# One kernel for three chained layers on one core: the narrow product of the first MLP taken once for two units with 512 moving columns, and new call orders from the fourth turn on

## The chip, the core and the metric

One Trainium2 chip, one of its cores. The metric is the device time in microseconds of one execution of the program, median of several runs. The engines are named as in the profile: PE (TensorE matmul), PEld (its weight loads), DVE (VectorE), ACT (ScalarE), POOL (GpSimd) and SP (SyncE, which here only issues DMAs).

## What is computed

```python
# layer 1: a recurrence over 768 steps, 4 batches x 8 heads, head size 48
for t in range(S):
    cur = einsum('bhd,bhe->bhde', u[None] * kt, vt)
    y[:, :, t] = einsum('bhd,bhde->bhe', rt, state + cur)
    state = wt[:, :, :, None] * state + einsum('bhd,bhe->bhde', kt, vt)
x = y.transpose(0, 2, 1, 3).reshape(3072, 384)
# layer 2 (first MLP): 384 -> 1024 -> 384
h = x @ w_in
solu = h * softmax(h)
x = layer_norm(solu) * g_ln @ w_out
# layer 3 (second MLP): 384 -> 2048 -> 384
r = maximum(x @ w2_in, 0)
return (r * r) @ w2_out
```

Everything is float32. The products of the two MLPs are made of three products of rounded parts (high x high, high x low, low x high), so that a "9-matmul" call is three slices of 128 rows times three terms.

## The kernel before

The 768 steps are cut into 12 units of 64 steps; a unit holds 256 tokens (4 batches x 64 steps). Two units make a block of 512 tokens. The three layers are pipelined over turns: in turn n the recurrence ("attention") works on unit n, the first MLP on unit n-1, and the second MLP on an earlier block, eight of its 16 hidden slices in each turn. Turns 0 to 2 are written out; after them `block_turns(m)` runs five times with two turns each (m = 0 to 4). The second MLP of the last block runs alone at the end.

Each engine runs its calls in order, and the order in a turn is written out by hand in tables: `PE_AT`, `DVE_AT`, `ACT_AT`, `POOL_AT`, `SP_AT`, one entry for each turn, a number for each call. Entries 0 to 2 are the first three turns, entries 3 and 4 the two turns of m = 0, entries 5 and 6 the two turns of every later m (`min(3 + 2 * m, 5) + turn`), so these two run four times each. Below, "first turns" are those of entries 3 and 5, "second turns" those of entries 4 and 6. All engines meet only through semaphores: an instruction at the head of an engine's queue that waits holds all behind it.

The calls on PE, with their lines:

- attention: `bonus` L522, `level` L547 and L551 (six levels, each in two halves), `k_natural` L562, `read_state` L574, `output` L587, `state_step` L598. `level(u, 0, h)` waits for the state that DVE's `add_state` (L860) makes out of `state_step` of the unit before.
- first MLP: `hidden1` L617 (four calls of nine matmuls with 512 columns), `ln_transpose` L631 (two calls of eight transposes), `narrow1` L648 (three calls d = 0, 1, 2 of 24 matmuls, 8 slices x 3 terms, with the 256 columns of one unit).
- second MLP: `up` L667 and `down` L684, nine matmuls with 512 columns each (in block 0, and in part of its calls, 256).

Between them stand ACT's `right_halves`, `place`, `take_level5`, `take_k`, `relu` (a relu and a square), `ln_high`, `take_narrow` and `y_high`, DVE's `row_max` L873, `gate` L878, `normalise` L900, `ln_low` L908, `square` L924 and L928, `bonus_product` L779 and `carry` L839, and POOL's carries of k (L1291). ACT's helper gives all its instructions line L1056, so they are told apart by tiles.

The output of a unit's attention is copied into `x_t` by ACT and DVE, and then `repack` on SP (L405) sends six small DMAs that move rows inside `x_t`; `x_high` and `x_low` split the result, and `hidden1` of the next turn reads it.

The second MLP's weights are split once into high and low parts by the `piece` calls, kept in HBM (`keep_piece`, L426, `split_w<-w`) and read back four slots ahead by `load_w2` (L434, `w<-split_w`, 768 KB each), which waits until the `down` that used the slot is over, and for the first read of a slice until the keep has landed.

`narrow1` writes the two banks `flex[:, 2]` and `flex[:, 3]`, which `hidden1` and `ln_transpose` use too; `take_narrow` empties them into `y_new`, and `y_high`, `y_low` split that for `up` of the next block.

Of the kernel before, what the change touches and what calls it, by code (L numbers as in the profile page):

```python
# [6 lines left out]
F32R = mybir.dt.float32r  # L7
# [5 lines left out]
P = 128  # L13
# [4 lines left out]
G = 2  # L18
# [13 lines left out]
KD = DM // P  # L32
# [33 lines left out]
    {"level": ((1, 0), (4, 6), (10, 12), (11, 13), (15, 14), (16, 17)), "bonus": (5, 3), "k_natural": 19, "output": 22, "state": 26, "read_state": 21,  # L66
     "hidden1": ((2, 7), (8, 9)), "ln": (18, 20), "narrow": (23, 24, 25)},
    {"level": ((4, 8), (10, 11), (16, 20), (17, 23), (21, 26), (22, 27)), "bonus": (3, 2), "k_natural": 31, "output": 34, "state": 37, "read_state":
     33, "hidden1": ((1, 5), (14, 15)), "ln": (30, 35), "narrow": (38, 39, 40), "up": (0, 6, 9, 13, 19, 24, 28, 36), "down": (-1, 7, 12, 18, 25, 29,
     32, 41)},  # L70
    {"level": ((3, 8), (5, 9), (12, 13), (14, 15), (21, 23), (22, 24)), "bonus": (4, 10), "k_natural": 31, "output": 34, "state": 37, "read_state":
     33, "hidden1": ((1, 6), (17, 18)), "ln": (29, 36), "narrow": (39, 40, 41), "up": (2, 7, 11, 20, 25, 28, 30, 38), "down": (0, 16, 19, 26, 27, 32,
     35, 42)},
    {"level": ((4, 2), (9, 3), (13, 14), (16, 15), (23, 21), (24, 22)), "bonus": (8, 5), "k_natural": 31, "output": 34, "state": 38, "read_state": 33,
     "hidden1": ((7, 11), (19, 20)), "ln": (30, 36), "narrow": (39, 40, 41), "up": (0, 6, 12, 18, 25, 28, 32, 37), "down": (1, 10, 17, 26, 27, 29, 35,
     42)},
    {"level": ((1, 2), (6, 11), (10, 14), (16, 15), (23, 22), (24, 25)), "bonus": (5, 7), "k_natural": 31, "output": 34, "state": 38, "read_state":
     33, "hidden1": ((4, 9), (18, 19)), "ln": (27, 35), "narrow": (39, 41, 42), "up": (3, 8, 12, 21, 26, 29, 32, 37), "down": (0, 13, 17, 20, 28, 30,
     36, 40)},
    {"level": ((1, 0), (5, 3), (9, 10), (12, 11), (19, 21), (20, 22)), "bonus": (6, 4), "k_natural": 30, "output": 33, "state": 41, "read_state": 32,  # L80
     "hidden1": ((7, 8), (17, 18)), "ln": (28, 36), "narrow": (38, 39, 40), "up": (2, 14, 16, 24, 26, 29, 34, 37), "down": (13, 15, 23, 25, 27, 31,
     35, 42)},
]
DVE_AT = [
    {"bonus": (0, 3), "carry": ((1, 5), (4, 7), (6, 10), (11, 15), (16, 18), (23, 33)), "w_products": 2, "scores": ((9, 13), (12, 19), (14, 21), (17,
     22), (20, 24)), "output": 30, "state": 32, "x_low": 34, "piece": {0: 25, 1: 26, 2: 27, 3: 28, 4: 29, 5: 31}, "masks": 8},
    {"bonus": (1, 0), "carry": ((3, 2), (6, 5), (10, 8), (16, 11), (20, 24), (34, 33)), "w_products": 4, "scores": ((13, 14), (15, 17), (21, 22), (26,
     25), (27, 30)), "output": 37, "state": 42, "x_low": 40, "max": (12, 18), "gate": (19, 28), "variance": (23, 31), "normalise": (29, 32), "ln_low":
     (35, 36), "y_low": 41, "piece": {6: 7, 7: 9, 8: 38, 9: 39}},
# [3 lines left out]
    {"bonus": (3, 0), "carry": ((4, 2), (7, 8), (10, 12), (18, 19), (27, 28), (43, 42)), "w_products": 5, "scores": ((9, 15), (14, 16), (20, 26), (22,  # L93
     30), (33, 35)), "output": 48, "state": 52, "x_low": 51, "max": (13, 31), "gate": (21, 37), "variance": (36, 41), "normalise": (38, 45), "ln_low":
     (44, 49), "square": (17, 23, 29, 34, 40, 47, 50, 53), "piece": {16: 1, 17: 6, 18: 11, 19: 24, 20: 25, 21: 32, 22: 39, 23: 46}},
    {"bonus": (0, 3), "carry": ((2, 4), (6, 5), (7, 8), (12, 10), (19, 15), (36, 32)), "w_products": 1, "scores": ((14, 11), (16, 13), (23, 22), (27,
     24), (30, 29)), "output": 40, "state": 43, "x_low": 45, "max": (18, 28), "gate": (20, 34), "variance": (25, 37), "normalise": (31, 39), "ln_low":
     (38, 41), "square": (9, 17, 21, 26, 33, 35, 42, 44), "y_low": 46},
    {"bonus": (1, 0), "carry": ((3, 2), (6, 5), (11, 12), (22, 17), (27, 26), (38, 36)), "w_products": 4, "scores": ((7, 13), (9, 14), (20, 18), (23,
     21), (31, 34)), "output": 41, "state": 45, "x_low": 46, "max": (15, 28), "gate": (19, 30), "variance": (25, 33), "normalise": (29, 39), "ln_low":  # L100
     (37, 43), "square": (10, 16, 24, 32, 35, 40, 42, 44), "take_block": 8},
    {"bonus": (2, 0), "carry": ((3, 1), (6, 5), (9, 8), (19, 13), (24, 18), (34, 30)), "w_products": 4, "scores": ((7, 10), (11, 12), (20, 17), (23,
     21), (28, 29)), "output": 40, "state": 45, "x_low": 46, "max": (14, 26), "gate": (16, 31), "variance": (25, 35), "normalise": (32, 36), "ln_low":
     (39, 41), "square": (15, 22, 27, 33, 37, 38, 42, 43), "y_low": 44},
]
ACT_AT = [
    {"side": ((0, 2), (7, 11), (14, 18)), "right": ((1, 6), (5, 9), (10, 12), (13, 15), (16, 17)), "place": (19, 21), "level5": (20, 22), "k_natural":
# [73 lines left out]


def diagonal_taken(u):

    return u * (IN_BK + 1) + 2


def build(nc, rT, rO, kT, wT, vN, uT, win, wout, gcol, w2in, w2out, scratch, out):
    with ExitStack() as ctx:
        def sb(name, shape, dt=F32):  # L190
            return ctx.enter_context(nc.sbuf_tensor(name, shape, dt))

        def sem(name):
# [1224 lines left out]
```

## Time and profile before

| | |
|---|---|
| median of 3 runs | 794.59 us (794.21, 794.59, 800.29) |
| the profiled execution: its own time | 796.15 us |
| its span, first to last instruction | 794.4 us, 25802 instructions |
| PE busy | 749.0 us, 94% |
| PEld busy | 636.6 us, 80% |
| DVE, ACT, POOL busy | 494.4 (62%), 445.0 (56%), 155.4 us (20%) |
| mean granted TensorE clock | 0.991 of full speed |

The profiled execution lies 1.56 us above the median, and 1.75 us of its time lie outside the span. Matmuls are pipelined and their ends are modelled in the profile, so that one matmul's shown duration is longer than the time from its start to the next one's start.

### The profile page before, as it was taken

How to read it: one execution, taken by the hardware profiler on the slowest of the kernel's cores; microseconds unless marked ns; L12 is line 12 of the kernel's file. 1: busy time of each engine (PE TensorE's matmuls, PEld its weight loads, DVE VectorE, ACT ScalarE, POOL GpSimd, SP SyncE). 2: the span in 40 equal slices, each digit the busy share in tenths (PEclk: the TensorE clock that was granted, in tenths of full speed). 3: DMA queues.
4: the chain of work that ended last, by engine and by line, in shares of the span. 5: the costliest groups of instructions: out<-in, count | busy, mean ns of one | idle time of the engine just before them, and what ended most of it. 6: DMA issues, size and time to landing. Idle time of an engine off the chain costs nothing.

```text
span 794.4 us, 25802 instructions
## 1 busy us (share of the span) xinstructions
PE 749.0 (94%) x10624; PEld 636.6 (80%) x10624; DVE 494.4 (62%) x1075; ACT 445.0 (56%) x967; POOL 155.4 (20%) x242
## 2 busy tenths in 40 slices
PE   2659999999899999999999999999999999999997
PEld 2549788789798888888788888788888889888886
DVE  6795986876558657647747646855745852543333
ACT  5786876765556746644745645664654762433322
POOL 5342140231311312211412220312320310000000
PEclk9988999999999999999999999999999999999999
DMA  6605725945443551742542443534254333344652
GB/s 178 215 23 197 255 73 198 340 175 204 176 144 124 200 204 50 234 144 89 200 153 100 166 173 127 194 116 144 98 197 145 120 122 126 119 159 142 213 189 93
DMA packets 34021, 125.54 MB, mean 158 GB/s; under 512 B 5104, under 2 KB 10608, under 8 KB 33904
## 3 DMA queue, kind: packets, MB, share of 16 engines
q1 hardware_dynamic: 33264, 123.13, 44.2%
q8 instruction: 85, 1.39, 0.7%
q10 hardware_dynamic: 640, 0.75, 0.3%
q14 instruction: 32, 0.26, 0.1%
HBM read 105.39 MB, written 17.30 MB: 154 GB/s over the span
## 4 chain that ended last, share of the span: by engine, by line
PE 76%; DMA 7%; DVE 7%; issue 4%; ACT 3%; SPq 3%; DVEq 0%; ACTq 0%
PE hid L667 23%; PE acc L684 22%; PE flex L648 11%; PE flex L617 8%; PE flex L547 4%; DMA w<-split_w 3%; PE flex L631 2%; PE flex L587 1%; PE flex L574 1%; DMA split_w<-w 1%; PE flex L562 1%; DVE r_t L839 1%; ACT r_right L1056 1%; SPq L405 1%; DVE ruk L779 1%
## 5 line engine op out<-in xcount | busy, mean ns | idle before, releaser
L667 PE MATMUL hid<-y_hi,w 128*128 128x512 f32 (+1 forms) x624 | 202.5, 382 | 4.9 <-DMA w<-split_w 3.6
L684 PE MATMUL acc<-g_hi,w 128*128 128x512 f32 (+1 forms) x624 | 200.1, 380 | 2.0 <-DVE g_lo L928 1.5
L1291 POOL TENSOR_TENSOR k_t<-k_t,w_up 128x256 f32<-128x256 f32 x120 | 85.6, 728 | 297.3 <-PE flex L547 254.2
L924 DVE TENSOR_TENSOR act<-act 128x512 f32<-128x512 f32 (+1 forms) x104 | 69.4, 667 | 114.9 <-ACT g_hi L1056 114.7
L667 PEld LDWEIGHTS hid<-y_hi,w 128*128 128x128 f32 x624 | 115.2, 188 | 28.6 <-DMA w<-split_w 4.9
L684 PEld LDWEIGHTS acc<-g_hi,w 128*128 128x128 f32 x624 | 115.2, 189 | 24.2 <-issue 2.2
L1056 ACT ACTIVATE r_right<-r_t 64x256 f32<-64x256 f32 x240 | 100.1, 417 | 35.1 <-DVE r_t L839 31.7
L684 PE MATMUL acc<-g_lo,w 128*128 128x512 f32 (+1 forms) x312 | 116.8, 374 | 0.0
L667 PE MATMUL hid<-y_lo,w 128*128 128x512 f32 (+1 forms) x312 | 116.7, 374 | 0.0
L1056 ACT ACTIVATE act<-hid 128x512 f32<-128x512 f32 (+1 forms) x104 | 58.6, 564 | 100.4 <-PE hid L667 99.9
L648 PE MATMUL flex<-ln_hi,out_hi 128*128 128x256 f32 x288 | 82.0, 285 | 0.5 <-DVE ln_lo L908 0.5
L648 PE MATMUL flex<-ln_lo,out_hi 128*128 128x256 f32 x288 | 81.5, 283 | 0.0
L648 PE MATMUL flex<-ln_hi,out_lo 128*128 128x256 f32 x288 | 81.4, 283 | 0.0
L928 DVE TENSOR_TENSOR g_lo<-act,g_hi 128x512 fp32r<-128x512 f32 (+1 forms) x104 | 70.5, 678 | 3.6
L684 PEld LDWEIGHTS acc<-g_lo,w 128*128 128x128 f32 x312 | 59.0, 189 | 9.3
L667 PEld LDWEIGHTS hid<-y_lo,w 128*128 128x128 f32 x312 | 58.9, 189 | 9.0
L1056 ACT ACTIVATE g_hi<-act 128x512 fp32r<-128x512 f32 (+1 forms) x104 | 62.3, 599 | 3.8 <-PE acc L684 0.5
L1056 ACT ACTIVATE y_new<-flex 128x256 f32<-128x256 f32 x36 | 13.7, 381 | 87.7 <-PE flex L648 87.7
L547 PEld LDWEIGHTS flex<-r_right,k_t 128*32 128x32 f32 x3584 | 40.3, 115 | 27.8 <-issue 15.0
L547 PE MATMUL flex<-r_right,k_t 128*32 128x32 f32 x3584 | 47.3, 203 | 14.4 <-DMA r_right<-in_rO 11.1
L839 DVE TENSOR_TENSOR r_t<-r_t,w_up 128x256 f32<-128x256 f32 x118 | 51.0, 450 | 12.9 <-ACT r_right L1056 12.8
L648 PEld LDWEIGHTS flex<-ln_hi,out_hi 128*128 128x128 f32 x288 | 55.2, 192 | 1.3 <-issue 0.6
(114 smaller groups left out, 1198.6 us busy)
## 6 DMA issues: line engine op xcount, KB each, us to landing
w<-split_w SPq DMA_DIRECT2D x88, 768.0 KB, 4.5
split_w<-w SPq DMA_DIRECT2D x16, 768.0 KB, 5.9
r_t<-in_rT SPq DMA_DIRECT2D x11, 512.0 KB, 5.6
w_t<-in_wT SPq DMA_DIRECT2D x11, 512.0 KB, 5.0
k_t<-in_kT SPq DMA_DIRECT2D x11, 512.0 KB, 6.3
v_n<-in_vN SPq DMA_DIRECT2D x12, 384.0 KB, 3.8
out<-o_stage SPq DMA_DIRECT2D x5, 768.0 KB, 4.5
o_stage<-in_w2in SPq DMA_DIRECT2D x16, 192.0 KB, 3.6
```

The lines of the kernel that those rows point to most:

```text
L405: sp.dma_start(x_t[HALF * i + D:HALF * (i + 1), k, :], x_t[src:src + HALF - D, KD, :]).then_inc(packed[k], 16)
L547: last = mm(score_bank(u, l, h)[block_rows(q % 2 * 2 + n), c:c + BK], left[:, o:o + BK], right[:, :, o // 2:(o + BK) // 2], start=True, st ...
L617: last = mm(h_banks(u, t)[:, f], x[:, k, toks], w[:, k, cols], start=n == 0, stop=n == len(terms) - 1)
L631: last = nc.tensor.transpose(h_banks(u, t)[:, half, n * P:(n + 1) * P], solu[:, t, j * P:(j + 1) * P], ident[:, :])
L648: last = mm(flex[:, MLP1 + d % 2, 0:TOK], w[:, j, rows], x[:, j, :], start=n == 0, stop=n == len(terms) - 1)
L667: last = mm(hid[:, cols], w2[:, step % RING, w, k * P:(k + 1) * P], y[:, k, cols], start=n == 0, stop=n == len(terms) - 1)
L684: last = mm(acc[:, d, cols], w2[:, step % RING, w, rows], gx[:, step % 2, cols], start=j == 0 and n == 0, stop=j == final and n == 2, skip ...
L839: e.tensor_tensor(right, right, left_w, ALU.mult).then_inc(r_ready[h], 1)
L924: e.tensor_tensor(act[:, step % 2, cols], act[:, step % 2, cols], act[:, step % 2, cols], ALU.mult).then_inc(g_ready, 1)
L928: e.tensor_tensor(g_lo[:, step % 2, cols], act[:, step % 2, cols], g_hi[:, step % 2, cols].bitcast(F32), ALU.subtract)\
L1056: return nc.scalar.activation(out_, in_, func, **more)
L1291: e.tensor_tensor(halves(k_t[K_BUF[l + 1]][:, half(h)], l)[:, :, 0, :], left, right_w, ALU.mult).then_inc(k_ready[h], 1)
```

## The change

`narrow1` is still called for units 0 and 1, each with its 256 columns. From unit 2 on it is called only for odd units, with the 512 columns of the unit and the one before it; `ln_hi` and `ln_lo` are made twice as wide (16 KB more for each partition in all) and `ln_high`, `ln_low` write each unit's half. The counts of the semaphores follow (`narrowed`), `hidden1` waits in addition until the transposes of the unit before have been read out of the shared banks, and `y_high` waits for one slice at a time where it waited for all three. A parameter of the program sets the scratch for dynamic DMAs to 1024. The tables keep the orders of turns 0 to 2 (entry 2 of `PE_AT` is renumbered by one, in the same order); entries 3 to 6 of all five tables are new.

```diff
+def narrowed(u):
+    return KD * (u + 1 if u < G else G + (u - 1) // G)
...
-        ln_hi, ln_lo = sb("ln_hi", [P, J1, TOK], F32R), sb("ln_lo", [P, J1, TOK], F32R)
+        ln_hi, ln_lo = sb("ln_hi", [P, J1, BLK], F32R), sb("ln_lo", [P, J1, BLK], F32R)
...
-                    wait(pe, ynew_ready, u * KD)
+                    wait(pe, ynew_ready, narrowed(u - 1))
+                    wait(pe, lnhi_ready, u * 4)
+                    wait(pe, lnlo_ready, u * 4)
...
-                    pe.wait_ge(ynew_ready, u * KD + 1)
-                rows = slice(d * P, (d + 1) * P)
+                    pe.wait_ge(ynew_ready, narrowed(u - 1) + 1)
+                rows, toks = slice(d * P, (d + 1) * P), y_columns(u)
...
-                    last = mm(flex[:, MLP1 + d % 2, 0:TOK], w[:, j, rows], x[:, j, :], start=n == 0, stop=n == len(terms) - 1)
+                    last = mm(flex[:, MLP1 + d % 2, toks], w[:, j, rows], x[:, j, toks], start=n == 0, stop=n == len(terms) - 1)
...
-                for d in range(KD):
+                for d in range(KD if u < G or u % G else 0):
                     if i == at["narrow"][d]:
                         narrow1(u, d)
...
-                a(y_new[:, d, g * TOK:(g + 1) * TOK], flex[:, MLP1 + d % 2, 0:TOK], ACT.Copy).then_inc(ynew_ready, 1)
+                a(y_new[:, d, y_columns(u)], flex[:, MLP1 + d % 2, y_columns(u)], ACT.Copy).then_inc(ynew_ready, 1)
...
-                s.wait_ge(ynew_ready, (n + 1 if n < G else (n - 1 + G - 1) * G) * KD)
                 for d in range(KD):
+                    s.wait_ge(ynew_ready, n * KD + d + 1)
...
-    nc = bacc.Bacc("TRN2", target_bir_lowering=False, num_devices=1)
+    nc = bacc.Bacc("TRN2", target_bir_lowering=False, num_devices=1, dynamic_dma_scratch_size=1024)
```

Of the tables, entries 3 to 6 of `PE_AT` written as orders (h0, h1 the halves of a level; l = `level`, hid = `hidden1`, n = `narrow1`; the order of `up` and `down` calls within a turn is theirs by number):

```
3 before: down0 hid up0 l0h0 bonus0 l1h0 hid up1 l0h1 l1h1 bonus1 up2 l2h0 l2h1 l3h0 l3h1 down1 hid hid down2 up3 l4h0 l5h0 l4h1 l5h1
          up4 down3 down4 up5 ln0 up6 k_natural down5 read_state output down6 ln1 state up7 n0 n1 n2 down7
3 after:  down0 hid up0 l0h1 l0h0 hid up1 bonus0 bonus1 l1h1 l1h0 up2 l2h1 l2h0 l3h1 l3h0 down1 hid up3 down2 hid l4h0 l4h1 l5h0 l5h1
          up4 down3 down4 up5 k_natural down5 read_state output ln0 up6 state ln1 up7 down6 down7
4 before: up0 down0 l0h1 l1h1 l0h0 bonus1 up1 hid bonus0 l1h0 down1 hid up2 l2h0 l2h1 l3h1 l3h0 down2 up3 hid hid l4h1 l5h1 l4h0 l5h0
          up4 down3 down4 up5 down5 ln0 k_natural up6 read_state output down6 ln1 up7 state n0 n1 n2 down7
4 after:  up0 down0 l0h0 bonus0 l0h1 bonus1 l1h1 l1h0 up1 hid hid down1 down2 up2 l2h1 l2h0 l3h0 l3h1 hid hid up3 l4h0 l4h1 l5h0 l5h1
          up4 down3 down4 up5 down5 ln0 k_natural down6 up6 read_state output ln1 up7 state n0 n1 n2 down7
5 before: down0 l0h0 l0h1 up0 hid bonus0 l1h0 bonus1 up1 hid l2h0 l1h1 up2 down1 l2h1 l3h1 l3h0 down2 hid hid down3 up3 l4h1 l4h0 l5h0 l5h1
          up4 ln0 down4 up5 down5 k_natural up6 read_state output ln1 down6 up7 state n0 down7 n1 n2
5 after:  hid up0 l0h0 bonus0 l0h1 l1h0 down0 up1 hid l1h1 bonus1 l2h0 up2 down1 down2 l3h0 l2h1 l3h1 hid hid down3 up3 l4h0 l4h1 l5h1 l5h0
          ln0 up4 down4 up5 down5 k_natural ln1 up6 read_state output up7 down6 state down7
6 before: l0h1 l0h0 up0 l1h1 bonus1 l1h0 bonus0 hid hid l2h0 l2h1 l3h1 l3h0 down0 up1 down1 up2 hid hid l4h0 l5h0 l4h1 l5h1
          down2 up3 down3 up4 down4 ln0 up5 k_natural down5 read_state output up6 down6 ln1 up7 n0 n1 n2 state down7
6 after:  l0h1 l0h0 up0 hid bonus0 bonus1 l1h0 l1h1 hid up1 down0 l2h0 l2h1 l3h0 l3h1 down1 up2 hid down2 hid l4h0 l4h1 l5h0 l5h1
          up3 down3 up4 down4 up5 k_natural ln0 down5 read_state ln1 output up6 down6 state up7 n0 n1 n2 down7
```

Of SP's orders, those of m = 0 (a number behind `w2` is the slice that `load_w2` reads):

```
3 before: load17 load18 load20 keep15 load19 load_r keep16 keep17 load21 keep19 load_odd load22 keep18 load_w keep20 keep21 load_k load23
          keep22 repack load_v w2:16
3 after:  load17 load18 keep15 keep16 keep17 load_w load19 load20 load_odd load_r load21 keep19 keep20 keep18 load23 load22 load_k keep21
          keep22 repack load_v w2:16
4 before: w2:17 load_r load_w keep23 w2:19 w2:18 w2:20 w2:21 load_k w2:22 w2:23 repack load_v load_odd w2:24 w2:25 w2:26
4 after:  w2:17 keep23 w2:18 load_r w2:19 w2:21 w2:20 w2:22 w2:23 load_odd repack load_v w2:25 load_w w2:24 load_k w2:26
```

In entry 5, ACT's order from relu4 on is now: relu4, place1, ln_high0, level5 of both halves, relu5, k_natural; SP's has `repack` behind the loads of slices 7 and 8 and ahead of those of 9 and 10.

## Rows read from the trace of the kernel before

**Rows 1.** The page: busy time and share of the span, instructions, by engine.

```profile
PE 749.0 (94%) x10624; PEld 636.6 (80%) x10624; DVE 494.4 (62%) x1075; ACT 445.0 (56%) x967; POOL 155.4 (20%) x242
```

**Rows 2.** Windows: length, busy of PE, PEld, DVE, ACT, POOL, clock, DMA.

```profile
0.00:120.00 120.00, 85.56 (x2106) 74.86 (x2107) 92.35 (x215) 85.36 (x195) 42.81 (x72) 0.96 0.48 156
...
180.00:240.00 60.00, 56.93 (x952) 52.44 (x951) 36.40 (x86) 32.87 (x81) 12.69 (x19) 0.97 0.52 182
...
360.00:480.00 120.00, 119.44 (x1730) 99.95 (x1721) 76.95 (x170) 69.43 (x152) 25.67 (x38) 1.00 0.43 152
```

**Rows 3.** Timeline of PE: first and last narrow1 matmul of a unit, then state_step.

```profile
474.25 0.28 PE L648 MATMUL flex<-ln_hi,out_hi 128*128 128x256 f32 x1
...
482.76 0.28 PE L648 MATMUL flex<-ln_hi,out_lo 128*128 128x256 f32 x1
482.97 0.94 PE L598 MATMUL flex<-v_n,k_flat 64*48 64x48 f32 x64
```

**Rows 4.** Timeline of PE around four level calls between two 512-column stretches.

```profile
447.00 0.39 PE L617 MATMUL flex<-in_hi,x_lo 128*128 128x512 f32 x1
447.31 0.46 PE L547 MATMUL flex<-r_right,k_t 128*32 128x32 f32 x32
...
448.52 0.50 PE L684 MATMUL acc<-g_hi,w 128*128 128x512 f32 x1
448.85 0.39 PE L684 MATMUL acc<-g_lo,w 128*128 128x512 f32 x1
449.08 0.40 PE L684 MATMUL acc<-g_hi,w 128*128 128x512 f32 x1
```

**Rows 5.** Waits of PE between 180 and 240 us: total, times, longest.

```profile
PE hid L667 <- DMA w<-split_w: 2.5, 1, 2.5
```

**Rows 6.** The chain that ended last, 170 to 215 us: start, length, what.

```profile
187.00 2.11 DVE ruk L779 x2
...
189.71 0.33 SPq L375
...
190.14 6.31 DMA split_w<-w
...
196.88 6.92 DMA w<-split_w
...
203.84 1.62 PE hid L667 x9
```

**Rows 7.** Windows, the twelve microseconds around that wait.

```profile
198.00:210.00 12.00, 9.48 (x174) 8.48 (x175) 7.93 (x23) 5.91 (x13) 4.70 (x7) 0.86 0.48 190
```

**Rows 8.** Timeline of SP: repack and load_v at the end of turn 3.

```profile
174.12 3.73 SPq L405 DMA_DIRECT2D x_t<-x_t  x6
177.89 0.58 SPq L398 DMA_DIRECT2D v_n<-in_vN  x1
```

**Rows 9.** The page's DMA issues: count, KB each, us to landing.

```profile
w<-split_w SPq DMA_DIRECT2D x88, 768.0 KB, 4.5
...
x_t<-x_t SPq DMA_DIRECT2D x66, 16.0 KB, 2.3
```

**Rows 10.** Timeline of ACT in a turn of entry 5.

```profile
395.79 0.60 ACT L1056 ACTIVATE act<-hid 128x512 f32<-128x512 f32 x1 [1.08 <-PE hid L667]
396.42 0.63 ACT L1056 ACTIVATE g_hi<-act 128x512 fp32r<-128x512 f32 x1
396.96 1.72 ACT L1056 ACTIVATE att<-att 32x256 f32<-32x256 f32 x4
398.70 2.24 ACT L1056 ACTIVATE att<-flex 32x128 f32<-32x128 f32 x8
400.97 1.09 ACT L1056 ACTIVATE ln_hi<-flex 128x512 fp32r<-128x512 f32 x2
```

**Rows 11.** The instructions on x_t: DVE's copies, ns least/median/most, first and last start.

```profile
L846 DVE COPY x_t<-flex x22: 683/688/694, 67.5 to 655.4; 64x512 f32<-64x512 f32 x22
```

**Rows 12.** Groups by line and shape: narrow1's weight loads, one of three alike.

```profile
L648 PEld LDWEIGHTS flex<-ln_hi,out_hi 128*128 128x128 f32 x288 | 55.2, 192 | 1.3 <-issue 0.6
```

More of the change, by code:

```diff
@@ L71 @@
[L71 to L82, printed above, removed]
+    {"level": ((1, 0), (4, 6), (10, 12), (11, 13), (15, 14), (16, 17)), "bonus": (5, 3), "k_natural": 19, "output": 22, "state": 26, "read_state":
+     21, "hidden1": ((2, 7), (8, 9)), "ln": (18, 20), "narrow": (23, 24, 25)},
@@ L83 @@
+    {"level": ((1, 0), (6, 7), (11, 12), (13, 14), (20, 21), (22, 23)), "bonus": (4, 5), "k_natural": 29, "output": 34, "state": 37, "read_state":
+     32, "hidden1": ((3, 8), (17, 19)), "ln": (30, 33), "narrow": (39, 40, 41), "up": (2, 9, 16, 24, 26, 28, 35, 38), "down": (10, 15, 18, 25, 27,
+     31, 36, 42)},
 ]
 DVE_AT = [
-    {"bonus": (0, 3), "carry": ((1, 5), (4, 7), (6, 10), (11, 15), (16, 18), (23, 33)), "w_products": 2, "scores": ((9, 13), (12, 19), (14, 21), (17,
-     22), (20, 24)), "output": 30, "state": 32, "x_low": 34, "piece": {0: 25, 1: 26, 2: 27, 3: 28, 4: 29, 5: 31}, "masks": 8},
@@ L96 @@
[L96 to L101, printed above, removed]
@@ L105 @@
+    {"bonus": (0, 1), "carry": ((2, 3), (10, 7), (12, 11), (20, 16), (24, 22), (33, 26)), "w_products": 4, "scores": ((5, 6), (9, 8), (17, 15),
+     (18, 23), (30, 29)), "output": 40, "state": 44, "x_low": 43, "max": (14, 27), "gate": (19, 34), "variance": (28, 36), "normalise": (32, 37),
+     "ln_low": (38, 41), "square": (13, 21, 25, 31, 35, 39, 42, 45), "y_low": 46},
 ]
 ACT_AT = [
-    {"side": ((0, 2), (7, 11), (14, 18)), "right": ((1, 6), (5, 9), (10, 12), (13, 15), (16, 17)), "place": (19, 21), "level5": (20, 22), "k_natural":
-     24, "output": 27, "x_high": 29, "repack": 28, "piece": {0: 3, 1: 4, 2: 8, 3: 23, 4: 25, 5: 26}},
@@ L112 @@
+    {"repack": 32, "side": ((0, 1), (12, 13), (15, 22)), "right": ((3, 4), (7, 6), (9, 8), (14, 10), (18, 19)), "place": (20, 24), "level5": (21,
+     25), "k_natural": 27, "output": 29, "x_high": 34, "exp": (11, 16), "squares": (17, 23), "ln_high": (26, 28), "narrow": (31, 35, 36), "y_high":
+     37, "piece": {6: 2, 7: 5, 8: 30, 9: 33}},
     {"side": ((0, 5), (14, 20), (23, 29)), "right": ((3, 4), (9, 7), (15, 12), (18, 21), (22, 27)), "place": (28, 33), "level5": (31, 34),
@@ L127 @@
+    {"side": ((1, 0), (6, 5), (15, 20)), "right": ((2, 3), (8, 7), (10, 9), (14, 13), (18, 17)), "place": (26, 21), "level5": (27, 24),
+     "k_natural": 29, "output": 33, "x_high": 37, "exp": (12, 23), "squares": (19, 28), "ln_high": (30, 32), "narrow": (36, 38, 39), "relu": (4,
+     11, 16, 22, 25, 31, 34, 35), "y_high": 40},
 ]
 POOL_AT = [
-    {"carry": ((0, 3), (2, 4), (5, 6), (7, 9), (8, 10), (11, 13)), "decay": 12, "clear": 14, "masks": 1},
-    {"carry": ((0, 1), (4, 2), (5, 3), (6, 7), (8, 9), (13, 12)), "decay": 11, "clear": 15, "root": (10, 14)},
```

116 lines of the change are left out of this document (64 added, 52 removed).

## The prediction

> **What bounds the kernel now.** I read four views in this order. The page's busy line says that PE is the engine to look at, and that the others are far from full [rows 1]. The windows say where PE is not busy: 34.4 us of its 45.4 idle microseconds lie in the first 120 us, whose orders the change keeps; another 3.1 lie between 180 and 240 us; in two turns of the steady state it is busy 119.44 of 120 us [rows 2]. So from about 240 us on PE sets the pace, and what a call costs there is the time from its first matmul's start to the start of what follows, not its busy time, because a matmul of 256 columns is shown with 0.28 us and the next one starts much earlier. The timeline gives that spacing. From the first to the last of the 72 matmuls of one `narrow1` set are 8.51 us and 71 steps: 0.120 us a step [rows 3]. Matmuls with 512 columns follow each other in 0.23 us [rows 4]; nine of them, a call, I take at 0.227 each, 2.04 us (the timeline's two decimals allow 0.225 to 0.23). Last, the waits and the chain explain the idle time near 204 us: PE waits 2.5 us for a weight slice [rows 5]. The chain under it is a queue on SP: `load_w` stood ahead of `keep23`, and could go only at 189.71, after that turn's bonus products and carries; the keep then took 6.31 us, slice 19 had to wait for its landing, and two slices asked for at once landed after 6.92 us [rows 6]. Around it the clock was granted at 0.86 on average over 12 us, so part of this ran at 1.2 instead of 2.4 GHz: 12 x 0.14 = 1.7 us more [rows 7].
>
> **The change part by part.** *The arithmetic.* Units 2 to 11 have 720 matmuls with 256 columns, five times 2 x 72 x 0.120 = 17.28 us. In their place stand 360 with 512 columns, five times 72 x 0.227 = 16.34 us. Saved: 0.94 us a pair, **4.7 us**, all of it on the engine that sets the end. The columns streamed are the same, so only what each matmul costs besides its columns is saved, 0.120 - 0.107 = 0.013 us, 0.107 being the 256 columns that 0.227 and 0.120 differ by. With 0.225 and 0.23 the term is 5.4 and 3.6.
>
> *The seams.* The new orders put calls of one kind next to each other. A stretch of wide matmuls pays at its ends: the last one before small calls takes 0.31, the first one after them 0.33 instead of 0.227, together 0.19 us [rows 4]. Counting stretches of `up`, `down`, `hidden1` and `narrow1` in the orders: entry 3 has 9 before and 8 after, entry 4 9 and 7, entry 5 10 and 8 (four turns), entry 6 9 and 7 (three turns; in the last turn, without attention, 3 and 3). That is 1 + 2 + 8 + 6 = 17 stretches less, 17 x 0.19 = **3.2 us**. Bounds: 0, if the small calls pay the same when they stand together, and 4, if small calls too lose a start.
>
> *The wait near 204 us.* In the new order of turn 4 `keep23` goes second on SP and `load_w` thirteenth, so slice 18 and 19 no longer queue behind it, and are asked for one after the other; PE reaches `up` 19 only after two `hidden1` pairs. I take the 2.5 us and the 1.7 us of the clock as gone. What is late next: `load_w2(16)`, first wanted at the very start of turn 4. It is issued behind `repack` and `load_v`, and `load_v` waits for `state_step`. From the end of `state_step`: some 2 us of the six repack issues (3.73 us long [rows 8], begun when the output was copied, while PE still did `up6` and the state), 0.58 for `load_v`, 4.5 for the slice [rows 8, 9], about 7.1 to 8. PE has until then `ln1`, `up7`, `down6`, `down7`: three calls, 6.1, and eight transposes, which I don't count on. Before, 8.6 us of `narrow1` stood here as well. So 0 to 1.9 us are late; I take 0.5, since the transposes take something, and no slow clock. Net **3.7 us**; bounds 4.2 and, if the slice is 1.9 late and the clock falls once more, 0.6. `load_w` itself, now behind `load_v`, has the 16 us of `narrow1` as cover.
>
> *What loses its cover.* Each first turn is now 8.6 us shorter on PE, and its chains on other engines are not. Two are near. First, `k_natural` waits for `take_level5` of both halves. From the end of `up4` ACT has a relu and a square, 0.60 + 0.63, `place1`, half of 1.72, `ln_high0`, 1.09, and both level5, 2.24: 5.4 us [rows 10]. PE has `down4`, `up5`, `down5`: 6.1 us. 0.7 us are left. Second, `output` to the next `hidden1`: two DVE copies 1.4 [rows 11], six repack issues 3.73, landing 2.3 [rows 8, 9], then a split on ACT and one on DVE of 256 columns, about 0.4 each (an estimate: 512 columns take 0.60 [rows 10]): some 8.3 us. Before, `narrow1` stood in between. Now PE has `up7`, `down6`, `state_step`, `down7`, two level calls and `up0`: 4 x 2.04 + 0.94 [rows 3] + 0.6 [half of the four calls in rows 4] = 9.7 us. 1.4 us are left. What is queued behind these waits: `x_high` is ACT's last call of the turn and `x_low` DVE's, and behind them stand the next unit's `right_halves`, `bonus_product` and `carry`, for which `bonus` and `level` 1 wait on PE, after `hidden1`. I price both at nothing, because the cover still holds by these rows, but I allow **1.5 us** over nine new turns for places where it doesn't; bounds 0 and 6 (1.2 us in each of five first turns).
>
> *At nothing.* The added waits of `hidden1` for `ln_hi` and `ln_lo` of the unit before: these are read in the middle of a turn, with `output`, `up7` and `down6` still to come, and a stretch that ends earlier cannot gain. `y_high` by slices: `up0` stands behind `down7` and `hidden1`, 4.1 us, which covered and will cover it. `take_narrow` with twice the columns: ACT waits for PE there. In a second turn ACT's `x_high` stands behind the first `take_narrow` and DVE's `add_state` behind `x_low`, so these come some 8 us after `state_step`; 16.3 us of `narrow1` cover them. The wider tiles and the scratch parameter add no instruction, and no row shows a DMA that would use the scratch; I take 0 from both sides.
>
> *Sum.* 4.7 + 3.2 + 3.7 - 1.5 = 10.1 us. Against the profiled execution's 796.15 that is 786.05; against the median, which lies 1.56 lower, **784.5 us**. I predict the median. With all good bounds 5.4 + 4 + 4.2 = 13.6, 781; a little of PE's other waits after 240 us could go as well, 779.
>
> **A rule beside the row.** The Trainium skill (TensorE: Matmul & The Clock Gate, Back-to-back issue gap) says that in a stream of weight loads and matmuls both set the spacing, 131 ns at 512 columns and 81 at 128. An estimate by it, 98 ns at 256 columns by a straight line, would save 72 x (2 x 98 - 131) = 4.7 us a pair instead of 0.94, 23 us in all. This trace disagrees at both widths, with 0.120 and 0.227.
>
> **The rivals.** *Short cover, no measurable change (0.25).* The two chains above fall short by about 1.2 us in every first turn, 6 us; then 8 of the 11.6 gained us shrink to about 4 to 6, and the time is 788 to 791, take 790. For it: the cover left is 0.7 and 1.4 us, and semaphores between engines are not in my sums. Against it: the orders before leave 0.56 us idle in 120 with chains of the same kind.
>
> *Slower (0.05).* The chain from `output` over `repack` to `hidden1` is late by 2.5 us or more in each of five first turns, and each such wait brings the slow clock, as the one near 204 us did: 5 x (2.5 + 1.7) = 21 us, less 11.6: 804 us. It decides from 2.3 us a turn, clock included. Against it: landing would have to take 6 us instead of 2.3.
>
> *The wait moves (0.05).* Slice 16 or 17 stands where slice 19 stood, with 2.5 us and the clock: the 3.7 are not gained, 788.
>
> *Weights set narrow1's pace (0.02).* A weight load is shown with 192 ns [rows 12], longer than the 120 ns of a step. If a 256-column step were as long as its weight load lets it be, a 512-column one would take 120 ns too; 360 steps are saved, 43 us, 752 us. Against it: other 512-column matmuls, each with a load of the same shape, take 0.23 us.
>
> **How the numbers follow.** The forecast has 0.63, between 779 and 789. With the two rivals that end at 788 and 790, up to 793, the range **779 to 793** holds about 0.85 to 0.9 by this count; I keep it, since the bounds of the cover reach there. A change of 1% is 7.9 us, about what a measurement can tell from none: faster by more means below 786.6. That is most of the forecast (0.56) and the last rival: 0.58. Within 1%: the rest of the forecast, both middle rivals and a part over: 0.37. Slower: 0.05.
>
> **What would show it.** `narrow1` with 360 matmuls of 512 columns, 0.227 us apart, and 144 of 256. PE's wait for `w<-split_w` near 200 us at most 1 us, and no window there with a clock under 0.95. Two steady turns in 118.3 us instead of 120. In the waits of PE, no `k_natural` on ACT's `att` and no `hidden1` on `x_hi` or `x_lo` over 0.5 us; if there are, once in each first turn, the cover was short and I am wrong on the third term. If `narrow1`'s step is not 0.227, the first is wrong; if the small calls between the stretches grow, the second.

## The result, and the profile after

Median 788.87 us (786.11 to 790.09, 8 runs) against 794.7 (793.03 to 800.29, 8 runs): ratio 0.992, 95% interval 0.9895 to 0.9945, some 6 us faster. The forecast was 784.5 and its range 779 to 793. The profiled execution took 788.64 us, its span is 786.9, the mean clock 0.991 as before. The executions of both kernels spread over 4 to 7 us, so a term of one microsecond is read from profiles, over several of them, and not from medians.

The busy line of the page, to be read beside [rows 1]: 360 matmuls fewer, 7.1 us less on PE.

```profile
PE 741.9 (94%) x10264; PEld 617.6 (78%) x10264; DVE 504.0 (64%) x1075; ACT 444.3 (56%) x952; POOL 164.4 (21%) x242
```

The timeline of PE at the ends of `narrow1` (now L655) after units 3 and 11:

```profile
237.67 0.39 PE L655 MATMUL flex<-ln_lo,out_hi 128*128 128x512 f32 x1
237.90 0.39 PE L655 MATMUL flex<-ln_hi,out_lo 128*128 128x512 f32 x1
238.12 0.28 PE L691 MATMUL acc<-g_hi,w 128*128 128x256 f32 x1
...
711.65 0.39 PE L655 MATMUL flex<-ln_hi,out_lo 128*128 128x512 f32 x1
711.88 0.39 PE L691 MATMUL acc<-g_hi,w 128*128 128x512 f32 x1
```

The step is 0.225 to 0.23 us, as forecast, against 0.120 in [rows 3] for half the columns. The starts of the `down` that follows are marks in both traces. It starts after the set of unit 1 at 127.29 (before: 126.32), after that of unit 3 at 238.12 (239.40), after that of unit 11 at 711.88 (719.41). So the 7.5 us between the two spans are made of: turns 0 to 2, 1.0 us longer (their orders are the old ones; the window below has a clock of 0.94 where [rows 2] have 0.96, and turn 2 an idle gap of 1.2 us more); the turns of m = 0, 2.25 shorter; the eight steady turns, 473.76 instead of 480.01, 6.25 shorter; the last part the same. The windows of the steady turns, before and after (length, then busy time of PE):

```profile
239.40:719.41 480.01, 478.02 (x6395) 403.41 (x6393) 293.27 (x641) 263.98 (x568) 86.90 (x132) 1.00 0.41 144
```

```profile
238.12:711.88 473.76, 472.46 (x6106) 388.26 (x6105) 302.35 (x639) 262.80 (x556) 93.23 (x132) 1.00 0.42 145
```

The steady turns were forecast 6.4 shorter (4 x 0.94 + 14 x 0.19) and are: 118.4 us for two of them, where the prediction named 118.3. Two further profiles of before's steady orders (with the scratch parameter, and with turn 4's queue, below) have 480.25 and 479.59, and a second one of after 473.99. In m = 0 the forecast was 5.2 (0.94, 3 x 0.19 and the 3.7 of the wait near 204 us), and less than half came.

The windows (columns as in [rows 2]) show where:

```profile
0.00:120.00 120.00, 85.23 (x2098) 74.28 (x2099) 92.47 (x215) 85.57 (x195) 42.93 (x72) 0.94 0.48 156
120.00:180.00 60.00, 56.04 (x865) 47.29 (x864) 43.96 (x92) 41.57 (x89) 15.29 (x19) 1.00 0.67 236
180.00:240.00 60.00, 59.78 (x909) 52.44 (x908) 37.82 (x91) 34.10 (x81) 12.92 (x19) 1.00 0.54 192
...
360.00:480.00 120.00, 119.91 (x1693) 98.25 (x1692) 79.75 (x169) 68.60 (x148) 27.54 (x38) 1.00 0.45 152
```

From 180 to 240 us PE is busy 59.78 of 60 at clock 1.00, where [rows 2] have 56.93 and 0.97: the wait for a slice and the slow clock are gone, as forecast. But turn 3, from 120 to 180, now has 4 idle microseconds. The waits of PE there (total, times, longest), all of them:

```profile
PE flex L552 <- issue: 2.6, 2, 2.4
PE flex L592 <- issue: 1.3, 1, 1.3
```

None is a wait for another engine or a DMA of data. "issue" says that PE waited for nothing that the profile shows. The timeline shows that these gaps lie inside calls:

```profile
139.27 0.27 PE L552 MATMUL flex<-r_right,k_t 128*32 128x32 f32 x9
139.71 0.68 PE L552 MATMUL flex<-r_right,k_t 128*32 128x32 f32 x55 [0.17 <-issue]
...
142.62 0.75 PE L552 MATMUL flex<-r_right,k_t 128*32 128x32 f32 x62
145.77 0.88 PE L552 MATMUL flex<-r_right,k_t 128*32 128x32 f32 x66 [2.40 <-issue]
```

The 128 small matmuls of levels 2 and 3 (four calls of 32) stop behind the 62nd and go on 2.40 us later. That is 30 matmuls into the second call of level 2, where no instruction waits for a semaphore. The DMA view has two queues of the kind "instruction"; q14 has 31 packets of 8 KB, and q8 (packets, MB, share):

```profile
q8 instruction: 82, 1.34, 0.7%
```

82 packets of 16 KB for 20,528 matmuls and weight loads are 250 of these a packet (before, 85 for 21,248, 250 again), and between the two gaps above lie 55 + 9 (an `up`) + 62 = 126 matmuls with their weight loads, 252. A packet of q8 is seen in the window 143.40 to 143.50, none in 143.20 to 143.40: it starts as PE stops, and PE goes on 2.3 us later. Before that the DMA engines were full: their share is 0.98, 1.03 and 1.06 in the three windows of 3 us from 130 to 139, and 0.93 from 139 to 142. So I took these gaps as PE waiting for its next packet of instructions, behind data in the DMA engines. The second half of this does not fit the gap of 1.3 us in `output` as well: in the 3 us before its packet starts, at 170.80, the share is 0.78, and while PE waits for it, to 173.05, it is 0.01. No rival of the prediction had this, so the experiments were turned on it. All "issue" gaps of PE together are 2.3 us in the profile before and 7.1 in the one after.

### The profile page after: what moved, and what is told of

The parts are those of the page before. It is cut to its first block, busy times and chain, and to the rows that moved or that the text cites. A ratio compares the mean times of both kernels' runs of the same rounds, so it can differ in the third digit from the quotient of the medians.

```text
span 786.9 us, 25069 instructions
## 1 busy us (share of the span) xinstructions
PE 741.9 (94%) x10264; PEld 617.6 (78%) x10264; DVE 504.0 (64%) x1075; ACT 444.3 (56%) x952; POOL 164.4 (21%) x242
## 4 chain that ended last, share of the span: by engine, by line
PE 86%; ACT 4%; issue 3%; DVE 3%; DMA 2%; SPq 1%; POOL 0%; DVEq 0%; ACTq 0%; POOLq 0%
PE hid L674 25%; PE acc L691 25%; PE flex L624 12%; PE flex L655 12%; PE flex L552 4%; PE flex L638 3%; PE flex L592 2%; PE flex L579 2%; ACT att L1064 1%; ACT r_right L1064 1%; PE flex L567 1%; PE flex L603 1%; PE flex L527 1%; PE flex L556 1%; DMA r_right<-in_rO 1%
## 5 line engine op out<-in xcount | busy, mean ns | idle before, releaser
L691 PE MATMUL acc<-g_hi,w 128*128 128x512 f32 (+1 forms) x624 | 197.4, 377 | 1.6 <-DVE g_lo L936 1.0
L1300 POOL TENSOR_TENSOR k_t<-k_t,w_up 128x256 f32<-128x256 f32 x120 | 91.3, 778 | 224.0 <-PE flex L552 176.6
L932 DVE TENSOR_TENSOR act<-act 128x512 f32<-128x512 f32 (+1 forms) x104 | 75.0, 721 | 83.2 <-ACT g_hi L1064 83.0
L936 DVE TENSOR_TENSOR g_lo<-act,g_hi 128x512 fp32r<-128x512 f32 (+1 forms) x104 | 75.4, 725 | 3.6
L655 PE MATMUL flex<-ln_hi,out_hi 128*128 128x512 f32 (+1 forms) x168 | 60.5, 360 | 0.1
L655 PE MATMUL flex<-ln_hi,out_lo 128*128 128x512 f32 (+1 forms) x168 | 60.3, 359 | 0.0
L655 PE MATMUL flex<-ln_lo,out_hi 128*128 128x512 f32 (+1 forms) x168 | 60.3, 359 | 0.0
L846 DVE TENSOR_TENSOR r_t<-r_t,w_up 128x256 f32<-128x256 f32 x118 | 55.8, 478 | 5.6 <-ACT r_right L1064 4.6
L624 PE MATMUL flex<-in_hi,x_hi 128*128 128x512 f32 x138 | 56.2, 407 | 0.2 <-DVE x_lo L873 0.2
L624 PE MATMUL flex<-in_hi,x_lo 128*128 128x512 f32 x138 | 54.8, 397 | 0.0
```

What stands on the lines that cost most here:

```text
L624: last = mm(h_banks(u, t)[:, f], x[:, k, toks], w[:, k, cols], start=n == 0, stop=n == len(terms) - 1)
L655: last = mm(flex[:, MLP1 + d % 2, toks], w[:, j, rows], x[:, j, toks], start=n == 0, stop=n == len(terms) - 1)
L691: last = mm(acc[:, d, cols], w2[:, step % RING, w, rows], gx[:, step % 2, cols], start=j == 0 and n == 0, stop=j == final and n == 2, skip ...
L846: e.tensor_tensor(right, right, left_w, ALU.mult).then_inc(r_ready[h], 1)
L932: e.tensor_tensor(act[:, step % 2, cols], act[:, step % 2, cols], act[:, step % 2, cols], ALU.mult).then_inc(g_ready, 1)
L936: e.tensor_tensor(g_lo[:, step % 2, cols], act[:, step % 2, cols], g_hi[:, step % 2, cols].bitcast(F32), ALU.subtract)\
```

## The experiments

Each is the kernel before or after with one thing changed, run beside the kernel before; ratios are against that. Lines of a table are shown cut.

**The wide product under the old orders.** After's code, all tables of before, `narrow1` of units 2 to 11 where the second turns had it.

> The narrow product once for two units, all orders those of before. My theory: the arithmetic is worth 4.7 us whatever the orders are, 0.94 us for each pair of steady turns, so each pair of turns from m = 1 on is shorter by 0.9 us than before; but in the first turn of m = 0 the 8.6 us that covered SP's queue are gone, so the wait for slice 19 near 200 us grows from 2.5 us to anything up to 11. In all 790 (wait unchanged) to 799 us. Rival, the orders made the whole gain and 512 columns none: pairs of turns as long as before, 794.7 us or more.

823.85 us (820.83 to 825.77, 6 runs), ratio 1.0334, 1.0301 to 1.0367. Far outside what I expected: 27 us slower. The waits of PE from 240 to 720 us, all of them:

```profile
PE flex L550 <- issue: 2.8, 1, 2.8
PE acc L649 <- issue: 2.5, 1, 2.5
PE flex L510 <- DVE att L763: 2.4, 1, 2.4
PE hid L632 <- DMA w<-split_w: 2.1, 2, 1.6
PE flex L510 <- DVE state L825: 2.0, 3, 0.7
PE flex L510 <- ACT k_t L1022: 1.7, 3, 0.6
PE flex L485 <- issue: 1.6, 1, 1.6
PE flex L510 <- issue: 1.5, 1, 1.5
```

and the window from 360 to 480, which answers to the last of [rows 2]:

```profile
360.00:480.00 120.00, 113.55 (x1646) 91.98 (x1645) 74.85 (x164) 65.86 (x142) 26.11 (x38) 0.97 0.39 138
```

Each first turn lost 8.6 us of PE work, and the chains of the recurrence on DVE and ACT that it had covered now show, with 6.1 us, and slices of the weights with 2.1. But the other half of the waits, 8.4 us, are "issue" gaps again, against 0.9 in after. Idle time goes from 0.56 to 6.45 us in 120, and the clock falls too (0.03 x 120 = 3.6 us). The eight steady turns take 501 us, 28 more than in after: 16 of idle time, 10 of a clock at 0.50 for 20 us, in four stretches that each begin inside one of the "issue" gaps or less than 1 us behind it. So under the old orders the saving of the product does not come out. How much of the 27 us is lost cover, and how much is where the packets ended, no run shows: these orders were not run with the packets shifted.

**The new orders without the wide product.** Before's code, the new tables, `narrow1` for each unit, in the first turns at their end.

> The new orders without the wide product: narrow product of each unit by itself with 256 columns, in the first turns put behind the last down call. My theory: it loses the arithmetic alone, 4.7 us, so 793.6 us, pairs of steady turns 0.9 us longer than in the changed kernel. Rival, the orders made the whole gain: 788.9 us. Rival, the new orders need the shorter first turns: over 795 us.

805.24 us (800.16 to 806.72, 6 runs), ratio 1.0096, 1.0064 to 1.0128: 8 us slower. My theory missed; the second rival's "over 795 us" fits the time, but see the last experiment. Its profile (the fastest run, span 798.4) has few waits for other engines; it has "issue" gaps of 11.4 us:

```profile
PE flex L505 <- issue: 8.3, 5, 2.6
PE flex L545 <- issue: 3.1, 3, 1.5
```

Its steady turns:

```profile
242.96:723.40 480.44, 476.41 (x6395) 403.36 (x6393) 303.35 (x639) 264.73 (x568) 94.25 (x134) 1.00 0.43 146
```

They take 480.4 us, 4.0 of them idle. 476.4 without the idle time against 480.0 - 2.0 = 478.0 before: the orders alone save 1.6 of the 2.7 us that I gave the seams there. After has 473.8 - 1.3 = 472.5, so the product saves 3.9 more; 3.8 was forecast.

**Turn 4's queue alone.** Before, with slice 23's keep ahead.

```diff
 SP_AT[4]
-    {"load_w": 2, ... "load_r": 1, ... "keep": {23: 3}},
+    {"load_w": 3, ... "load_r": 2, ... "keep": {23: 1}},
```

> The kernel before, and only SP's order of turn 4 changed: keep23 ahead of load_r and load_w. My theory: the wait of 2.5 us near 204 us and the slow clock behind it (1.7 us) are due to that queue alone, so both go: 790.5 us, and no wait for split_w over 0.5 us between 180 and 240 us. Rival, the wait only moves to another slice or to load_w's readers: 793.5 to 795 us, with a wait of 1 us or more in the same window.

794.99 us (792.11 to 799.7, 12 runs), ratio 0.9977, 0.995 to 1.0004: 1.8 us or nothing. The wait of [rows 5] is gone from the profile (PE 59.60 of 60 us busy from 180 to 240, clock 1.00). So the profile is that of the theory and the time that of the rival. The mechanism is right; its price is 1.8 us by the ratio, and the interval ends at 4.0, short of the 4.2 us that I took from one execution. The turns of m = 0 take 110.41 us in this profile.

**The scratch parameter alone.** Before, with `dynamic_dma_scratch_size=1024`.

> The kernel before with nothing but the scratch for dynamic DMAs set to 1024. My theory: it costs and gains nothing, 795 us, within 0.5% of before. Rival, it moves buffers or delays DMA issue: over 799 us. Beside that it is a second profile of before's orders: the 2.5 us for slice 19 near 204 us should stand in it again.

794.08 us (792.53 to 798.6, 10 runs), ratio 1.0001, 0.9976 to 1.0025: it costs and brings nothing. Since it is before in all else, its profile is a second one of before's orders. PE's waits from 180 to 240 us, and the window of [rows 7]:

```profile
PE hid L667 <- DMA w<-split_w: 0.5, 1, 0.5
PE flex L587 <- issue: 0.3, 1, 0.3
```

```profile
198.00:210.00 12.00, 11.50 (x209) 10.03 (x196) 9.18 (x27) 7.84 (x19) 5.14 (x7) 1.00 0.64 246
```

The same wait, 0.5 us instead of 2.5, with the clock at 1.00 instead of 0.86. The turns of m = 0 take 110.80 us, against 113.08 in the profile that I predicted from and 110.83 in after. So of what the third term was to bring, some 2 us belonged to that one execution, which lay 1.56 us above the median.

**After with the orders of turns 3 and 4 of before.**

> The changed kernel with the orders of before in the two turns of m = 0 (entries 3 and 4 of all tables). My theory: against the changed kernel's 788.9 us it gets back the wait near 204 us (4.2 us, up to 12.8 where the missing narrow product leaves it without cover) and loses 0.6 of joined stretches, but it is rid of the two gaps inside calls of small matmuls that the changed kernel has in turn 3 (2.4 and 1.3 us, which no semaphore ends): 789.5 to 798 us; the gaps inside calls near 145 and 172 us below 0.8 us. Rival, the orders of m = 0 are worth nothing: 788.9 us. If the gaps stay at 2.4 and 1.3 us with the old orders, they are not a matter of these orders.

795.65 us (793.22 to 797.37, 12 runs), ratio 0.9986, 0.9965 to 1.0008: 5 us slower than after by the ratios, 7 by the medians, within the theory's range. The gaps inside calls are 0.88 and 0.82 us instead of 2.4 and 1.3, close to what the theory asked for. The waits from 180 to 240 us, and the window:

```profile
PE hid L632 <- DMA w<-split_w: 5.1, 2, 2.9
PE flex L510 <- ACT k_t L1022: 0.8, 1, 0.8
PE hid L632 <- ACT act L1022: 0.7, 1, 0.7
```

```profile
180.00:240.00 60.00, 53.34 (x861) 46.07 (x861) 34.06 (x81) 30.82 (x75) 12.86 (x19) 0.94 0.53 192
```

Here the 8.6 us of `narrow1` that stood ahead of turn 4 are gone and the queue is the old one: the slices are 5.1 us late instead of 2.5 and the clock is 0.94. 2.1 us of this are the first `up` of turn 4, the lack of cover that the prediction feared for slice 16; 2.9 are slice 19 again, behind the old queue. The new orders of turn 4 avoid both.

**Is there a gap in level 2 because levels 2 and 3 stand together?** After, `down1` moved between them.

```diff
 PE_AT[3]
-  "level": (..., (15, 14), ...), "down": (0, 16, ...)
+  "level": (..., (16, 15), ...), "down": (0, 14, ...)
```

> The changed kernel with one call moved: in turn 3 PE does down1 between level 2 and level 3 of both halves instead of behind level 3. My theory by now: PE stood 2.4 us inside a level call at 145.8 us because its own instructions were not there: four bonus and level calls, one up call and four level calls use up their instructions faster than the next block of them (queue q8, 16 KB each) arrives, so 2.0 us of down1 among them shorten the gap to under 1 us, at the price of one more stretch, 0.19 us: 787 us. Rival, the gap comes from the other DMAs of that time (they are busy to the full from 130 to 142 us), whatever PE does: the gap stays at 2.4 us, 789 us.

789.58 us (787.7 to 791.56, 7 runs), ratio 0.9934, 0.9908 to 0.9961. Missed: a gap of 1.61 us stands behind the same 62nd matmul, two before level 2 ends. The call put behind it has not moved the gap.

**Is it what SP issues?** After, SP's order of turn 3 as before: slices and keeps by turns, `load_w` late.

> The changed kernel with SP's order of turn 3 as before, all else new. Theory of the instructions: the gap near 145 us stays above 1.5 us, since PE's calls are as dense; 788 to 791 us. Rival, the other DMAs make the gap: with SP's old order it is as small as in the kernel before, 0.6 to 0.9 us, and the time 787 us.

790.32 us (786.06 to 791.52, 12 runs), ratio 0.994, 0.992 to 0.9959. The PE program is after's, and the 128 matmuls of levels 2 and 3 now run through:

```profile
140.87 1.63 PE L510 MATMUL flex<-r_right,k_t 128*32 128x32 f32 x128
```

The packet that started at 143.4 starts at 139.0 here, and the DMA engines ahead of it are nearly empty. The window from 136 to 139 us, in after and then here (the last but one number is the DMA share):

```profile
136.00:139.00 3.00, 3.00 (x50) 2.26 (x51) 2.60 (x4) 2.44 (x6) 0.00 (x0) 1.00 1.06 379
```

```profile
136.00:139.00 3.00, 3.00 (x137) 2.41 (x136) 2.68 (x6) 2.44 (x7) 0.39 (x1) 1.00 0.15 36
```

So the rival has the gap right and the time wrong: ACT stands for 3.74 us before it can split a slice of the weights, with a relu behind that, and from 120 to 180 us PE waits for the relu, with a slow clock after it (0.94 over the 60 us, worth 3.6):

```profile
PE hid L632 <- ACT act L1022: 4.3, 1, 4.3
```

**Is traffic enough?** After, with 64 further copies of 512 KB between two places in HBM during m = 2 and 3; nothing reads them.

> The changed kernel with more traffic: in the four turns of m = 2 and 3 SP issues two extra copies of 512 KB from HBM to HBM behind each weight slice (64 in all, data that nothing reads). If other DMAs delay PE's instructions, the waits of PE inside calls that no semaphore ends grow from 0.5 us to 4 us or more between 360 and 620 us. If only the density of the calls decides, they stay under 1 us; waits for split_w, later by the extra traffic, may add up to 20 us either way and are counted apart.

795.48 us (one run). The window from 360 to 480 us:

```profile
360.00:480.00 120.00, 117.73 (x1674) 95.88 (x1673) 76.70 (x165) 67.02 (x144) 27.05 (x38) 0.99 0.74 282
```

The DMA share is 0.74 instead of 0.45. The waits for slices cost 3.5 us from 360 to 620 us. The "issue" gaps there, the window of the expectation:

```profile
PE flex L559 <- issue: 2.6, 2, 2.2
```

That is neither "4 us or more" nor "under 1 us"; after has 0.9 and its second profile 1.2. Up to 600 us they are only 0.4. The gap of 2.2 us ends at 615.65, at the instruction where after stops for 0.5 us and its second profile for 1.0; the last two copies went out at 608.58, and the DMA share in the 3 us before the packet starts is 1.27. So a mean share of 0.75 makes few gaps. That data in the DMA engines just when a packet is due lengthens one fits this profile, but it is a single one.

**The packets moved.** After, with unit 0's first `bonus` call written twice in turn 0.

```diff
+ if u == 0 and h == 0:
+     last = mm(flex[...], ruk[:, o:o + BK], heads[:, :], start=True, stop=True)   # the same matmul again
```

> The changed kernel with the 64 matmuls of the first bonus call of unit 0 written twice, one behind the other: the same values, 128 more PE instructions (64 matmuls, 64 weight loads), early in turn 0 where PE is less than half busy. Theory (the gaps inside calls come from the supply of PE's instructions in packets of about 257, late while the DMA queues are full): every boundary of a packet lies 64 matmuls earlier, so the gap of turn 3 is no longer behind the 62nd matmul of level 2; it stands within a few matmuls of the end of the up call ahead of it, or, if the next boundary is the late one, near the 126th matmul of level 2, or it is gone. Rival (something on PE or in its banks at that matmul itself): the gap of about 2.4 us stands behind the same 62nd matmul. Time: 787 to 792 by both, the bonus calls themselves 0.7 us at most.

A call has 32 such matmuls, not the 64 that I wrote (the page counts 10,296 instead of 10,264), so by the theory the place moves by 32. The timeline of PE in turn 3, then a call in turn 4:

```profile
141.47 0.45 PE L554 MATMUL flex<-r_right,k_t 128*32 128x32 f32 x30
143.62 1.19 PE L554 MATMUL flex<-r_right,k_t 128*32 128x32 f32 x98 [1.71 <-issue]
...
187.16 0.40 PE L676 MATMUL hid<-y_hi,w 128*128 128x256 f32 x2
191.45 0.28 PE L676 MATMUL hid<-y_lo,w 128*128 128x256 f32 x1 [3.88 <-issue]
```

The gap stands behind the 30th of the 128 matmuls (the "126th matmul" of my expectation counts levels 2 and 3 together): 32 earlier, to the matmul. The rival, something at the 62nd matmul itself, is out. The 1.30 us gap inside `output` is gone, and another of 3.88 us has come inside an `up` of turn 4, with a mean clock of 0.88 from 186 to 200 us. The DMA engines were full ahead of it, until its packet started at 189.1:

```profile
186.00:189.10 3.10, 1.57 (x100) 1.44 (x96) 3.02 (x7) 0.83 (x2) 1.94 (x3) 1.00 1.02 414
```

790.56 us (one run).

**Later keeps, to cure the gap.** After, in turn 3 `keep16`, `keep17` and `load_w` behind `load_odd`; and after again, beside it.

> The changed kernel, with one thing other in SP's order of turn 3: keep 16, keep 17 and load_w stand behind load_odd, so they are issued after the level 3 calls and not ahead of the loads of slices 19 and 20; these loads come earlier by it. Theory (the 2.4 us gap in level 2 near 144 us is an instruction packet late behind three keeps of 768 KB in full DMA queues): the gap is under 0.5 us, no wait of the relu on DMA or pieces takes its place, and the m = 0 pair is 2 us shorter: 786.5 to 787.5 against 788.9. Rival (the packet is late for another reason, or the keeps only move the full queues to the level 4 calls or to a wait for pieces): a gap or a wait of 1 to 4 us stands elsewhere in turns 3 and 4, 788 to 791.

> The changed kernel as it is, as a second profile and a second set of times beside the version with the keeps later. If the gap in level 2 near 144 us belongs to the program and not to one execution: behind the same 62nd matmul, 1.5 to 2.6 us, and the four steady pairs 118.3 to 118.7 us a turn pair of one unit each; median 788 to 789.5. If it is chance of one execution: the gap is not there or is under 0.5 us.

789.67 us (785.69 to 795.07, 12 runs), ratio 0.994, 0.9914 to 0.9965, against 787.6 (785.15 to 794.23, 12 runs), 0.9916, 0.9892 to 0.994. Not better. With the keeps later the gap in level 2 is 0.29 us, but the relu is late by 2.9: the rival. (The gap in the `output` call is 2.2 us, but it is 2.0 in after again too; both profiled executions lie 4 us above their medians.) The timeline of ACT says why:

```profile
150.64 0.84 ACT L1022 ACTIVATE w<-o_stage 128x768 fp32r<-128x768 f32 x1 [4.02 <-DMA split_w<-w]
151.38 0.58 ACT L1022 ACTIVATE act<-hid 128x512 f32<-128x512 f32 x1
```

A slice can be split into its slot only when the keep has read what was there; the relu stands behind the split. Early keeps fill the DMA engines when PE's packet is due, late ones hold ACT. After again has its gaps at the same instructions as after, behind the 9th matmul of level 1 (0.87 us) and behind the 62nd of levels 2 and 3:

```profile
142.10 0.68 PE L552 MATMUL flex<-r_right,k_t 128*32 128x32 f32 x55 [0.87 <-issue]
147.61 0.88 PE L552 MATMUL flex<-r_right,k_t 128*32 128x32 f32 x66 [1.88 <-issue]
```

The place is the same in both profiles of this program, the length (1.88 and 2.40 us) belongs to the execution. Its steady turns take 473.99 us.

**The same shift under the new orders without the wide product.** The kernel of 805.24 us, with the doubled `bonus` call.

> The kernel before with the new orders and narrow1 for each unit (it took 805.24 us), with the first bonus call of unit 0 written twice: 32 matmuls and 32 weight loads more in turn 0, nothing else. Theory (much of what the new orders cost without the wide product is where the boundaries of the instruction packets fall: its profile shows 8.5 us in five gaps inside calls): the gaps stand behind other matmuls, in turn 3 32 matmuls earlier, and the median moves by more than 3 us, most likely down, to 796 to 802. Rival (it is the orders themselves, waits and covers that fit the wide product only): 803 to 807, with the gaps elsewhere but the same sum of waits.

795.51 us (792.82 to 798.81, 12 runs), ratio 0.9987, 0.9958 to 1.0015. 32 matmuls more, and 9.7 us less in the median, 8.7 by the two ratios, each against before beside it. In turn 3 the gap stands behind the 31st of the 128 matmuls where it stood behind the 63rd, 32 earlier:

```profile
145.49 0.88 PE L505 MATMUL flex<-r_right,k_t 128*32 128x32 f32 x65 [1.58 <-issue]
```

```profile
143.56 1.19 PE L507 MATMUL flex<-r_right,k_t 128*32 128x32 f32 x97 [1.70 <-issue]
```

The "issue" gaps of its profile, 4.9 us instead of 11.4:

```profile
PE flex L507 <- issue: 4.1, 4, 1.7
PE flex L547 <- issue: 0.8, 1, 0.8
```

The difference, 6.5 us, is that of the two spans, 798.4 and 791.9. So the orders themselves are not slower than the old ones without the wide product; where the packets ended was.

The traces of all 14 profiles have 87 "issue" gaps of 0.15 us or more. 73 of them stand at the same remainder by 256 in the count of PE's instructions (matmuls, weight loads and the few others that the trace records, 21,075 in after); the other 14 are one gap of 1.0 us near 52 us, in turn 0, that every profile has. PE goes on 2.2 to 2.7 us after the start of a q8 packet in 71 of the 73.

## Why the prediction was right, and where not

The time lies within the range, 4.4 us above the forecast, and that is in part luck: the steady turns came as forecast, but the upper end of the range was drawn for a cover that falls short, and what filled it was something else.

*The arithmetic* held: spacing 0.227, 3.9 us over the steady turns between the profiles with and without the wide product (4.6 against the second one without), 3.8 forecast. The rival by which the weight loads set the step is out.

*The seams* are too large: 1.6 us instead of 2.7 in the steady turns, as far as one profile without the wide product tells. The second one with these orders, with its packets shifted, shows less: 481.74 - 2.97 idle = 478.8 us, with a clock of 0.83 from 240 to 250 us, which is worth 1.7, so 477.1 against 478.0. That these 0.19 us a stretch go away with the stretch was argued, and is half shown.

*The wait near 204 us* is the term that failed in size: "I take the 2.5 us and the 1.7 us of the clock as gone", net 3.7. They are gone, but a second profile of the same orders has 0.5 us there and no slow clock, and the change of the queue alone brought 1.8 us by the ratio, 4.0 at most. Against these two profiles (110.80 and 110.41 us) after's turns of m = 0, 110.83 and in the second profile 111.85, gain nothing: what the new orders saved there went into the gaps of turn 3. I had seen that the profiled execution lay 1.56 us above the median and took that off the level, but left its one outlying wait in the sum at full price.

*The lost cover* cost nothing in the new orders: in after, no `k_natural` waits for ACT's `att` behind turn 2, and the only wait for `x_lo` is 0.2 us in turns 0 to 2. The 1.5 us allowed were not needed. That lost cover can cost is shown by the old orders with the wide product, for 8 us of waits in the steady turns; the 27 us are not shown to be all of it. My rival "slower" had the right mechanism, for a kernel that was not the one predicted.

*What was missing*: 4.8 us more in gaps of the instruction supply (7.1 against 2.3, with the 1.0 us near 52 us in both; 9.0 in the second profile of after, 3.1 in the second of before). The prediction had no term for them. The sum without the wait's excess (about 2), the seams' (1) and the allowance (1.5 to the other side), and with the gaps, is 10.1 - 2 - 1 + 1.5 - 4.8 = 3.8 us, where the medians differ by 5.8: the right size, within the spread of the runs.

Open: why a packet is late at one boundary and not at another. Full DMA engines ahead of it are part of it (turn 3 with the other order on SP; the share is 1.02 ahead of the gap of 3.88 us in turn 4), but they are not always there: before with the scratch parameter has a gap of 1.1 us in `output` at 171 us whose packet starts behind 3 us of idle DMA engines:

```profile
166.90:169.90 3.00, 3.00 (x67) 2.36 (x68) 2.96 (x6) 2.51 (x5) 0.00 (x0) 1.00 0.00 0
```

That PE does small matmuls faster than packets come may be the rest; this is argued and not shown. No version here beats after: its gaps traded places with waits.

## What to carry to other kernels

A wait taken out of a profile counts at full price only if a second execution shows it too; look at whether the profiled one lies above the median, and give the excess to its outliers. When work is taken from a stretch that covers chains on other engines, try the order and the saving as one change: here the saving alone was 27 us slower than before, and the orders alone 8 us slower or not at all, by where the packets ended. And when two versions differ by some microseconds for no reason in their waits, look at "issue" gaps inside calls, and shift the program by a few instructions that do no harm before judging an order: 32 matmuls in an idle stretch were worth some 9 us. It is by the same rule that the 27 us above are not yet a judgement on the old orders.

## What the runs showed of the hardware

PE's instructions arrive in 16 KB packets on a DMA queue of their own, one for some 250 matmuls and weight loads. A late packet stops PE inside a call for 0.2 to 3.9 us, mostly in small matmuls, of which PE does 128 in 1.6 us, and, but for the one gap near 52 us that every profile has, only at places that lie a multiple of 256 instructions apart. At which of these places PE stops, and for how long, differs a little between profiles of the same PE program: before has a gap of 0.6 us at 142 us that it lacks with the scratch parameter, and there one of 1.1 us at 171 us that before lacks. In the two kernels with 32 more matmuls ahead of it the place lay 32 matmuls earlier. A long stop is followed by a slow clock in places: 0.88 on average over 14 us around the one of 3.88 us.
